# Two MLPs alternated by halves of eight chunks, inputs turned in blocks by VectorE and DMA, and a remade start

**Trace summary.** The page is one execution under the profiler, slowest core; times in us unless marked ns, Lnnn a source line. Parts: engine busy times, 40 slices in busy tenths (PEclk is TensorE's granted clock), DMA queues, the critical chain, the costliest instruction groups (busy, mean ns, idle before and its releaser), DMA issues.

```text
span 1230.6 us, 17705 instructions
## 1 busy us (share of the span) xinstructions
PE 1189.2 (97%) x5254; PEld 975.9 (79%) x5254; DVE 1050.6 (85%) x1711; ACT 809.4 (66%) x1428; POOL 50.5 (4%) x40
## 2 busy tenths in 40 slices
PE   2899999999999999999999999999999999999998
PEld 1677778888888888888888888888888888888886
DVE  8999998889889898988889898798988889867765
ACT  2686576675857667576665857667576675757654
POOL 4321300000000000000000000000000000000000
PEclk9999999999999999999999999999999999999999
DMA  6312110100101010010100101010010000000001
GB/s 175 104 28 76 36 42 8 36 14 25 26 1 39 10 36 14 0 46 3 36 14 23 26 0 41 9 36 13 1 49 1 1 14 1 13 1 9 5 1 27
DMA packets 63332, 32.07 MB, mean 26 GB/s; under 512 B 52880, under 2 KB 59024, under 8 KB 63248
## 3 DMA queue, kind: packets, MB, share of 16 engines
q1 hardware_dynamic: 63248, 31.21, 9.5%
HBM read 24.89 MB, written 6.29 MB: 25 GB/s over the span
## 4 chain that ended last, share of the span: by engine, by line
PE 88%; DVE 9%; ACT 1%; issue 1%; DMA 0%; POOL 0%; DVEq 0%; SPq 0%; ACTq 0%; POOLq 0%
PE hidden L382 43%; PE sum_main L401 9%; PE sum_tail L402 9%; PE sum_main L397 9%; PE sum_tail L399 9%; PE sum_main L398 9%; DVE act_lo L696 2%; DVE mixed L635 2%; DVE act_full L723 1%; PE turned L415 1%; DVE product L630 1%; DVE curve L705 1%; DVE act_full L708 1%; DVE result L630 1%; ACT act_hi L525 0%
## 5 line engine op out<-in xcount | busy, mean ns | idle before, releaser
L525 ACT ACTIVATE act_hi<-act_full 128x512 fp32r<-128x512 f32 x512 | 322.8, 630 | 271.8 <-DVE act_full L708 233.6
L696 DVE TENSOR_TENSOR act_lo<-act_full,act_hi 128x512 fp32r<-128x512 f32 x512 | 355.9, 697 | 80.5 <-ACT act_hi L525 71.8
L401 PE MATMUL sum_main<-act_lo,down_hi 128*128 128x512 f32 x512 | 200.8, 392 | 8.2 <-DVE act_lo L696 8.0
L382 PE MATMUL hidden<-in_hi,up_hi 128*128 128x512 f32 x512 | 201.7, 394 | 1.3 <-DVE act_full L723 1.0
L397 PE MATMUL sum_main<-act_hi,down_hi 128*128 128x512 f32 x512 | 202.1, 395 | 0.0
L382 PE MATMUL hidden<-in_lo,up_hi 128*128 128x512 f32 x512 | 200.4, 391 | 1.0 <-DVE in_lo L642 1.0
L382 PE MATMUL hidden<-in_hi,up_lo 128*128 128x512 f32 x512 | 200.4, 391 | 0.0
L382 PE MATMUL hidden<-in_tail,up_tail_hi 128*128 128x512 f32 x512 | 200.3, 391 | 0.0
L382 PE MATMUL hidden<-in_tail,up_tail_lo 128*128 128x512 f32 x512 | 200.0, 391 | 0.0
L402 PE MATMUL sum_tail<-act_lo,down_tail 128*128 128x512 f32 x512 | 199.8, 390 | 0.0
L399 PE MATMUL sum_tail<-act_hi,down_tail 128*128 128x512 f32 x512 | 199.4, 390 | 0.0
(11 more groups left out here) (61 smaller groups left out, 1079.9 us busy)
## 6 DMA issues: line engine op xcount, KB each, us to landing
x_win<-in_x SPq DMA_DIRECT2D x14, 960.0 KB
out<-raw_up SPq DMA_DIRECT2D x360, 16.0 KB, 1.4
raw_down<-in_moe_w_out SPq DMA_DIRECT2D x8, 384.0 KB, 4.3
raw_up<-in_moe_w_in SPq DMA_DIRECT2D x8, 256.0 KB, 3.1
raw_up_tail<-in_moe_w_in SPq DMA_DIRECT2D x16, 128.0 KB, 3.6
x_win<-in_x SPq DMA_DIRECT2D x2, 945.0 KB
logits<-in_weight_gen SPq DMA_DIRECT2D x16, 112.0 KB, 2.1
out<-result SPq DMA_DIRECT2D x1, 384.0 KB, 2.3
```

Source lines behind the costliest of these rows:

```text
L382: last = nc.tensor.matmul(bank[:, :], w[m][:, cols], v[m][b][:, :], start=k == 0, stop=k == 4)
L401: nc.tensor.matmul(main[:, :], down_hi[m][:, q, :], lo[:, :], start=False, stop=final)
L525: nc.scalar.activation(act_hi[q % 4][:, :], act_full[q % 2][:, :], ACT.Copy).then_inc(act_hi_ready, 1)
L696: nc.vector.tensor_tensor(act_lo[q % 4][:, :], act_full[q % 2][:, :], act_hi[q % 4][:, :].bitcast(FP32), ALU.subtract).then_inc(act_lo_rea ...
```

**Timings so far.**

| what | value |
| --- | --- |
| time, median of 3 runs | 1232.31 us (1231.77 to 1232.43) |
| the profiled execution | 1232.36 us, its span 1230.6 us |
| PE busy | 1189.2 us (97%), 5254 matmuls |
| DVE busy | 1050.6 us (85%) |
| ACT busy | 809.4 us (66%) |
| POOL busy | 50.5 us (4%) |
| chain that ended last | PE 88%, DVE 9%, ACT 1% |
| PE in 110 to 600 us, 600 to 1100 us | busy 485.89 of 490 us, 500.00 of 500 us |
| PE in 40 to 60 us, 60 to 110 us | busy 16.09 of 20 us, 47.02 of 50 us, granted clock 0.91 and 0.97 |
| PE waits in 110 to 1200 us, three entries | 2.2, 1.2 and 0.5 us |
| one transpose `turned<-identity,mixed` | 272 ns, overlapping its neighbours |
| one chunk on DVE, first MLP | 424 + 686 + 697 ns |
| one chunk on DVE, second MLP | 686 + 697 ns |
| stores of one tile | 24 of 16 KB, landing 1.4 us after issue; in 600 to 640 us they are on the way from about 617 to 630 us |
| last matmul of the MLPs | starts at 1223.52 us, 0.39 us |

**Reference program.**

```python
def _attn_ref(x, weight_gen):                  # x (2, 4096, 192), weight_gen (2, 4096, 8, 7)
    w = np.exp(weight_gen - np.max(weight_gen, axis=-1, keepdims=True))
    w = w / (np.sum(w, axis=-1, keepdims=True) + 1e-09)
    x_pad = np.concatenate([np.zeros((B, 6, D)), x], axis=1)
    x_unf = x_pad[:, np.arange(S)[:, None] + np.arange(7)[None, :], :].reshape(B, S, 7, 8, 24)
    return np.einsum('bshk,bskhg->bshg', w, x_unf).reshape(B, S, D)

def _moe_ref(x, w_in, w_out):                  # w_in (192, 2048), w_out (2048, 192)
    h = x @ w_in
    g = np.where(h >= 1, h, np.where(h <= -1, 0.0, (h + 1) ** 2 / 4))
    return g @ w_out

def _moe2_ref(x, w_in, w_out):
    h = x @ w_in
    return (h - np.tanh(h)) @ w_out

# result = _moe2_ref(_moe_ref(attention.reshape(8192, 192), ...), ...)
```

**Modification.** The loop's order is now, for a tile `now` and the next one `ahead`: first MLP of `ahead`, chunks 0 to 7; second MLP of `now`, 0 to 7; first MLP of `ahead`, 8 to 15; second MLP of `now`, 8 to 15. The mixed tile is no longer turned by TensorE: VectorE transposes its 32x32 blocks in place into `result` (`flip`), and 24 DMAs put the blocks where they belong, the main part in `in_lo`, the tail in `end_main`. The bank of `turned` becomes a fourth bank of `hidden`. The tiles 0 and 1 have no adds on VectorE: TensorE transposes each of the seven products and accumulates them in PSUM. Ahead of that, TensorE transposes the identity 22 times. The first window of x is loaded in four parts, with a semaphore each for three stages. The weights are waited for part by part, GpSimd starts to split after the mixing of tile 0 and does 128 columns of the first piece ahead of the rest. Only half of tile 1's first MLP comes before the second MLP of tile 0. At the end the tail is folded by a matmul with `fold` in place of the copy and the adds, and two queues store half of the last tile each.

```diff
+WARM = 22
+    SUM_STEPS = SOFTMAX_STEPS + K
+    HC = CH // 2
-        hidden = [... for i in range(3)]
-        turned = ctx.enter_context(nc.psum_tensor("turned", [P, TOK], FP32))
+        hidden = [... for i in range(4)]
+        SUM_BANKS = ((hidden[2], hidden[3]), (sum_main[FIRST], sum_tail[FIRST]))
+        def body(c, i=None, mixes=True, softens=True):
...
+            ended, now, ahead, mixed_tile, soft = (tile_of(c + d, i) for d in (-1, 0, 1, 2, 3))
             return [
-                Phase(SECOND, tile, n0, ..., mid=Tile(row + parity, 1 - parity),
-                      attention=attend(mixes, MIXING, (0, 1, 2) + tuple(range(6, CH))) ...),
-                Phase(FIRST, Tile(row + 1, parity), n0 + CH, ..., turn=mixes, turn_at=(2, 5), end=tile,
-                      attention=attend(softens, SOFTMAX, (6, 7, 9, 10, 12, 13), exp=8) ...),
+                Half(FIRST, ahead, 0, n0, end=ended,
+                     attention=attend(mixed_tile, mix[3:5], (1, 7)[:len(mix[3:5])])),
+                Half(SECOND, now, 0, n0 + HC,
+                     attention=attend(mixed_tile, mix[5:12], tuple(range(7))[:len(mix[5:12])])),
+                Half(FIRST, ahead, 1, n0 + 2 * HC, flip=mixed_tile if mixes else None, flip_at=1,
+                     attention=attend(mixed_tile, mix[12:], (0,)[:len(mix[12:])])
+                     + (attend(soft, SOFTMAX, (2, 3, 5, 6, 6, 7), exp=4) if softens else [])),
+                Half(SECOND, now, 1, n0 + 3 * HC, mid=ahead, turn=mixed_tile if mixes else None, turn_at=(0, 1),
+                     attention=attend(soft, MIXING[:3], (2, 6, 7)) if softens else []),
             ]
         PROLOGUE = [
-            Phase(FIRST, Tile(0, 0), ...), Phase(FIRST, Tile(0, 1), ...),
-            Phase(SECOND, Tile(0, 0), ...), Phase(FIRST, TILE2, ...),
+            Half(FIRST, Tile(0, 0), 0, 0, sums=SECOND, new_weights=True,
+                 attention=attend(TILE1, range(SOFTMAX_STEPS, SUM_STEPS - 1), (2, 3, 4, 5, 6, 7)),
+                 turn=TILE1, turn_products=tuple(zip((3, 4, 5, 6, 7), range(SOFTMAX_STEPS, SUM_STEPS - 2))),
+                 splits=((0, 1, 2), (1, 1, 3), (3, 2, 0), (4, 2, 1), (5, 2, 2), (6, 2, 3), (7, 3, 0))),
+            Half(FIRST, Tile(0, 0), 1, HC, ...),
+            Half(FIRST, TILE1, 0, 2 * HC, ...),
+            Half(SECOND, Tile(0, 0), 0, 3 * HC, ...),
+            Half(FIRST, TILE1, 1, 4 * HC, ...),
+            Half(SECOND, Tile(0, 0), 1, 5 * HC, ...),
+        ] + body(1)

+            def move_blocks(s, b):                                   # SyncE's queue
+                sp.wait_ge(blocks_ready, s - 1)
...
+                for e in range(D // Q):
+                    target, at = (main, e * Q) if e < P // Q else (tail, e * Q - P)
+                    for a in range(P // Q):
+                        sp.dma_start(target[at:at + Q, :, a, :],
+                                     blocks[a * Q:(a + 1) * Q, :, e, :]).then_inc(blocks_loaded, 16)

+            pool.wait_ge(att_step, steps_before(1))                  # GpSimd, ahead of its splits
+            for at, (lo, raw, hi) in enumerate(((up_lo, raw_up, up_hi), (up_tail_lo, raw_up_tail, up_tail_hi))):
+                pool.wait_ge(weights_hi, at + 1)
+                nc.gpsimd.tensor_tensor(lo[0][:, 0:P], raw[0][:, 0:P], hi[0][:, 0:P].bitcast(FP32),
+                                        ALU.subtract).then_inc(first_lo, 1)

+            def turn_product(s, step):                               # TensorE
+                n, source = summed_product(s, step)
+                pe.wait_ge(att_step, steps_before(s) + step + 1)
+                for part, lo in enumerate((0, D - P)):
+                    for j in range(J):
+                        last = nc.tensor.matmul(SUM_BANKS[s][part][:, j * P:(j + 1) * P], source[:, j, lo:lo + P],
+                                                identity[:, :], is_transpose=True,
+                                                start=step == SOFTMAX_STEPS and j == 0,
+                                                stop=step == SUM_STEPS - 1 and j == J - 1)
...
-            turn_input(0, 0)
-            turn_input(0, 1, bank=hidden[0])
+            for _ in range(WARM):
+                nc.tensor.transpose(hidden[0][:, 0:P], identity[:, :], identity[:, :])
+            for step in range(SOFTMAX_STEPS, SUM_STEPS):
+                turn_product(0, step)

+            def flip(s):                                             # VectorE
+                dve.wait_ge(att_step, steps_before(s) + ATT_STEPS)
+                nc.vector.transpose(result[:, :, :].rearrange("p j d -> p (j d)"),
+                                    mixed[:, :, :].rearrange("p j d -> p (j d)")).then_inc(blocks_ready, 1)
...
+            def input_hi(s, b, part):                                # ScalarE, from tile 2 on
...
+                    act.wait_ge(blocks_loaded, s * (16 * STORES) - 16 * STORES)
+                    main, tail = in_lo[FIRST][b][:, :].bitcast(FP32), raw_tail
```

More of the change, by code:

```diff
@@ L51, in mixing_and_mlps @@
     ATT_STEPS = SOFTMAX_STEPS + 2 * K - 1
+    SUM_STEPS = SOFTMAX_STEPS + K
+    HC = CH // 2
     ROUNDS = (TILES - 6) // 2
-    assert B == 2 and TAIL == 64 and TILES >= 8
+    assert B == 2 and TAIL == 64 and TILES >= 10 and TILES % 2 == 0
     ctx = ExitStack()
@@ L138, in mixing_and_mlps @@
         x_lo_ready = sem("x_lo_ready")
+        blocks_ready = sem("blocks_ready")
+        blocks_loaded = sem("blocks_loaded")
         output_turned = sem("output_turned")
@@ L169, in attend @@
             return [(tile, list(zip(steps, slots)), exp)]
[L182 to L189, removed]
-                self.sums = kind if sums is None else sums
[L191 to L205, removed]
@@ L223, in mixing_and_mlps, with __init__ @@
[L223 to L226, removed]
+        class Half:
+            def __init__(self, kind, tile, h, n0, attention=(), flip=None, flip_at=None, turn=None, turn_at=(),
+                         mid=None, end=None, splits=(), new_weights=False, sums=None, mid_sums=FIRST,
+                         turn_products=()):
+                self.kind, self.s, self.parity, self.h, self.n0 = kind, tile.s, tile.parity, h, n0
+                self.l0 = tile.s * CH + h * HC
+                self.attention, self.flip, self.flip_at = attention, flip, flip_at
+                self.turn, self.turn_at, self.turn_products = turn, turn_at, turn_products
+                self.mid, self.end, self.splits, self.new_weights = mid, end, splits, new_weights
+                self.sums = kind if sums is None else sums
+                self.mid_sums = mid_sums
@@ L227, in mixing_and_mlps @@
+        TILE1, TILE2, TILE3 = Tile(0, 1, summed=True), Tile(1, 0), Tile(1, 1)
+        SPLITS_EARLY = ((0, 0), (0, 1), (0, 2), (0, 3))
+        SPLITS_NEXT = ((1, 0), (1, 1))
         PROLOGUE = [
[L228 to L242, removed]
-        ]
@@ L244, in mixing_and_mlps @@
[L244 to L254, removed]
@@ new lines, in mixing_and_mlps @@
+            Half(FIRST, TILE1, 0, 2 * HC, mid=Tile(0, 0), mid_sums=SECOND,
+                 attention=attend(TILE2, MIXING[0:2], (6, 7)),
+                 splits=((0, 5, 0), (1, 5, 1), (2, 5, 2), (6, 5, 3))),
+            Half(SECOND, Tile(0, 0), 0, 3 * HC, new_weights=True,
+                 attention=attend(TILE2, MIXING[2:10], range(8)),
+                 splits=tuple((q, 6 + q // PARTS, q % PARTS) for q in range(2 * PARTS))),
+            Half(FIRST, TILE1, 1, 4 * HC, flip=TILE2, flip_at=3,
+                 attention=attend(TILE2, MIXING[10:], (0, 1, 2)) + attend(TILE3, SOFTMAX, (3, 4, 6, 6, 7, 7), exp=5)),
@@ new lines, in mixing_and_mlps @@
+            Half(SECOND, Tile(0, 0), 1, 5 * HC, new_weights=True, mid=TILE1, turn=TILE2, turn_at=(1, 2),
+                 attention=attend(TILE3, MIXING[:3], (2, 6, 7))),
+        ] + body(1)
+        EPILOGUE = body(TILES - 4, softens=True) + body(TILES - 3, softens=False) + body(TILES - 2, mixes=False, softens=False) + [
+            Half(SECOND, Tile(TILES // 2 - 1, 1), h, 2 * CH * TILES - CH + h * HC, sums=FIRST,
+                 end=(Tile(TILES // 2 - 1, 0), None)[h]) for h in range(2)
+        ]
@@ new lines, in loop_halves, with window, load_part @@
+        def loop_halves(i):
+            return body(2, i) + body(3, i), Half(SECOND, tile_of(1, i), 1, i * (4 * CH) + 5 * HC + 2 * CH)
+        block = ctx.enter_context(nc.Block())
+        def window(b, row, p0, p1, r0, r1):
+            first = row * (TOK * D) + (b * S + J * p0 - HALO + r0) * D
+            return bass.AP(tensor=x.tensor, offset=first, ap=[[J * D, p1 - p0], [1, (r1 - r0) * D]])
+        def load_part(queue, b, p0, r0, r1, loaded):
+            queue.dma_start(x_win[b][p0:P, r0:r1, :].rearrange("p r d -> p (r d)"),
+                            window(b, 0, p0, P, r0, r1)).then_inc(loaded[b], 16)
@@ L264, in _, with load_logits @@
             down_rows = [w.rearrange("(c p) d -> p c d", p=P) for w in (w_out1, w_out2)]
[L266 to L271, removed]
```

(202 more changed lines are left out.)

242 lines of the change are left out of this document (147 added, 95 removed).

**Predicted.** TensorE was taken to bound the kernel: 1232.3 - 13.6 - 10 + 4 + 5.8 - 8 - 4 - 2 = 1204.5, taken as 1203 us since part of the split waits hides the act_lo waits; range 1192 to 1213.

**Effect.** About level: a run takes 0.25% more time than it did.

| what | before | changed |
| --- | --- | --- |
| time, median of 11 runs each | 1232.43 us | 1235.05 us (1233.97 to 1237.83) |
| ratio to before | | 1.0025 [1.0016, 1.0034] |
| span of the profiled execution | 1230.6 us | 1233.8 us |
| chunk 0, start of its last matmul down | 35.19 us | 27.66 us |
| chunk 64 | 202.00 us | 190.82 us |

A forecast was written before the change was run, and what follows sets the result against it.

The forecast's parts named there:

- The steady part has no wait of TensorE, so only the transposes go, -13.6 us: Steady tiles: alternating halves gives nothing, only TensorE's eight input transposes a tile go, 0.97 us each tile, -13.6 for 14 tiles.
- as long as the 24 stores, 13 us, within 16 us from flip to use: Each tile: its 24 block moves take as long as its 24 stores, 13 us, within the 16 us available.
- strongest way to slower: Contention makes the moves 4 us late, ScalarE stalls, 14 tiles lose about 3 us each: 1245 us; slower in all 0.04.
- -10 for the mixing: Start: six adds go and GpSimd is held back, so the first tile's products are done near 13.5 us: -10 us.
- +4 for the splits: Start: GpSimd's weight splits become the limit, the second and the fifth chunk wait about 2 us each: +4 us.
- +5.8 for tile 1's transposes: Start: TensorE sums tile 1 in 56 transposes of 0.12 us instead of eight: +5.8 us.
- -8 for waits: Before chunk 48 VectorE has some 19 us less; most act_lo waits, 6.8 us and a later 3.9, go: -8 us.
- -4 for slow matmuls: With the warm-up and fewer gaps, slow matmuls cost less: -4 us.
- The end, -2 us: At the end of the kernel: -2 us.

The follow-up runs named there:

- later slots: The changed kernel with ScalarE and VectorE taking the moved blocks at chunks 2 and 3 of the second MLP's second half, not 0 and 1: 1220.84 us.

**Why the prediction was wrong.**

The prediction was 1203 us, range 1192 to 1213; the kernel took 1235.05 us, slower than before by 0.25%. The main cause: ScalarE waits at every tile for 24 block moves (DMAs that put the 32x32 blocks of the mixed tile, transposed by VectorE, where they belong) that land after it needs them. With separate waits for the 16 moves of the main part and the eight of the tail, and not one move, slot or queue changed, the kernel took 1213.95 us, 21.1 us less. The second cause is the loop's back edge, which stops ScalarE for 2.0 to 2.3 us in both kernels and had been free: with the loop written out as well the kernel took 1204.97 us, 9.0 less again. Together they are 30.1 us, and the forecast missed by 32. The shares depend on the order: with the loop written out while the moves stayed late the kernel took 1229.25 us, 5.8 less, and the separate waits then gave 24.3.

- "The steady part has no wait of TensorE, so only the transposes go, -13.6 us": this step failed. From chunk 64 to 480 (512 chunks in all, 32 a tile) the change cost 16.0 us. The transposes did go, since with both causes mended a tile takes 72.5 us and not 73.5. But no wait before did not mean no wait after: the new order has a transfer on ScalarE's path and less slack behind it.
- The moves, "as long as the 24 stores, 13 us, within 16 us from flip to use": the size was wrong, and the verdict with it. They are issued one by one on SyncE's queue at 0.64 us each, 15.4 us, where a store takes 0.49 us (24 in 11.8 us), and the last lands 1.3 us after its issue is done, some 16.7 us in all and not 13. From the end of VectorE's transpose (the flip) to the time ScalarE is free it is 15.4 us too, in the tile at 637 to 653 us. So they were late by 0.9 to 2.1 us at 13 tiles and by 4.1 at the first. The prediction's strongest way to slower was this very mechanism, at 4 us late and 1245 us; it had been given 4 in 100 together with every other.
- ScalarE waited 1.6 us a tile on average (22.0 by 14), worth 1.5 us a tile in the end (21.1 by 14). What it owed was still owed when the back edge came, so TensorE waited 2.2 to 2.9 us four times, and about 4 us with a granted clock of 0.59 followed each, a loss of some 1.7 us. Where the wait at an edge was only 0.7 to 1.0 us, in the kernel with separate waits, the granted clock behind it stayed 1.00. The Trainium skill, TensorE: Matmul & The Clock Gate, Part 1, has two levels of this clock, 1.2 and 2.4 GHz; the trace agrees, with matmuls starting 0.42 and 0.227 us apart.
- The back edge was not in the prediction. Its idle time stood in the trace of before, 2.10 us of ScalarE named "issue". With the loop of the kernel before written out its tiles kept their 73.5 us, so it had slack to hide it; in the changed kernel it costs 2.2 us an edge even with the separate waits (952.0 us from chunk 64 to 480, and 943.4 with the loop written out). Which part of the new order took the slack no run separates. The Trainium skill, Runtime: NRT & Kernel Launch, Instruction fetch mechanics, says that a taken branch whose target isn't in the window of prefetched pages must fetch it by DMA first. The idle time at each edge, gone when the loop is written out, is in keeping with that; that it is a fetch no run here shows.
- The start: -10 for the mixing, +4 for the splits, +5.8 for tile 1's transposes, -8 for waits, -4 for slow matmuls, -12.2 us in sum; the transposes of tiles 2 and 3, 1.9 us, also go ahead of chunk 64, which makes -14.1 there. Measured: -11.2, with the late moves already at work; with the separate waits chunk 64 came at 187.49 us, which is -14.5. So the sum held, but by luck, since its terms were off both ways. The products were done at 11.7 us and not 13.5: besides the six adds and GpSimd (beside it two products and one add had taken 2.0 us each), VectorE's first product began at 5.57 us and not at 7.45, where it had waited 1.88 us for the first window of x. The first chunk began 11.2 us earlier. The second and the fifth chunk did not wait for GpSimd. The stop ahead of the first matmul down was one of 4.6 us for VectorE's first product of tile 1, with slow matmuls behind it (granted clock 0.61 from 24 to 32 us), so that the first down came only 7.5 us earlier. These 8 us at 0.61 lose some 3 us, as much as 0.95 and 0.97 lost before from 25 to 110 us, so the -4 for slow matmuls did not come. TensorE's waits for `act_lo` up to 110 us did go, from 6.8 to 0.8 us.
- The end, -2 us: measured -1.7.

The Trainium skill, DMA: Bandwidth & Descriptors, Issuing engines are not separate DMA queues, calls the sequencer's time to initiate a DMA usually small relative to the DMA itself. Here the measurement differs: a move of 16 KB takes 0.64 us to issue and lands 1.8 us after the issue began, and in a row of 24 the issuing is 15.4 us of some 17.

**What to carry to other kernels.**

When work leaves an engine that is busy nearly all the time for a chain of small DMAs, count them times the issue time of one (read it from the profile for the same shape, not for another), add the landing, and compare with the time until the first reader, not the last. Give each reader a semaphore for what it reads: here that alone was worth 21.1 us of 1235. And look for idle time that costs nothing yet, such as an engine's stop at a loop's back edge: a new order that uses up the slack beside it makes it cost.

**What the runs showed of the hardware.**

- SyncE issued moves within SBUF (16 KB, 32 partitions, 4 runs of 128 bytes in each) every 0.64 us, and stores of 16 KB every 0.49 us; they landed 1.8 and 1.4 us after the issue.
- A back edge of the loop stopped ScalarE for 2.0 to 2.3 us, in both orders. Behind a wait of TensorE of 2.2 to 2.9 us there the granted clock was 0.59 for about 4 us; behind waits of 0.7 to 1.4 us, in the kernels with separate waits or later slots, it stayed 1.00.
- Writing the loop out did nothing for the steady part of the kernel before, while TensorE's first wait grew by 5.4 us (28.4 for 23.0 us).
